# Last keys and last queries turned as full blocks of 128 rows in a top-k attention with a gated product

### What does this kernel compute?

```python
# q, k, v: (4, 8, 576, 64) fp32; x after attention: 2304 tokens x 512
scores = scale * np.matmul(q, k.transpose(0, 1, 3, 2))
kth = np.partition(scores, -32, axis=-1)[..., -32:-31]
scores = np.where(scores >= kth, scores, -1e9)
scores = scores - np.max(scores, axis=-1, keepdims=True)
attn = np.exp(scores)
attn = attn / (np.sum(attn, axis=-1, keepdims=True) + 1e-09)
x = np.matmul(attn, v)               # then heads side by side: 2304 x 512
out = ((x @ w_a) * (x @ w_b)) @ w_out    # w_a, w_b: 512 x 1536; w_out: 1536 x 512
```

### What does the change do?

The keys: every block is now turned with 128 rows. For the fifth block the lower 64 rows of `k_rows` are set to zero once, by VectorE, ahead of its other work; TensorE waits for that before its first turn. The queries: the two pairs of a tail unit lie one below the other in the 128 rows, loaded by two transfers, and are turned by one transpose; `q_loads` counts the transfers. `q_rows` loses a dimension.

```diff
--- before.py
+++ after.py
@@ -152,7 +152,7 @@
         ident = sb("ident", [P, P])
         k_rows = sb("k_rows", [P, 2, NB, 2, D])
         k_whole = sb("k_whole", [P, S])
-        q_rows = sb("q_rows", [P, QBUF, 2, 2, D])
+        q_rows = sb("q_rows", [P, QBUF, 2, D])
 
         k_t = sb("k_t", [P, KPAIRS, 2, S], fp32r)
         q_t = sb("q_t", [P, 2, 2, 6 * D], fp32r)
@@ -251,6 +251,7 @@
         s_qzero = sem("s_qzero")
         s_vpad = sem("s_vpad")
         s_keep = sem("s_keep")
+        s_kpad = sem("s_kpad")
         ld_k = [sem("ld_k0"), sem("ld_k1")]
         ld_q = [sem(f"ld_q{n}") for n in range(QBUF)]
         ld_v = [sem(f"ld_v{n}") for n in range(KB)]
@@ -314,6 +315,10 @@
 
             return 3 * (u + 1)
 
+        def q_loads(u):
+
+            return 16 * sum(len(UNITS[x][2]) for x in range(u % QBUF, u + 1, QBUF))
+
         def pairs_until(u):
             b, t, pairs, place = UNITS[u]
             return b * KB + max(pairs) + 1
@@ -353,10 +358,12 @@
                     return
                 b, t, pairs, place = UNITS[u]
                 wait(sp, qt_done, u - QBUF + 1)
-                head, w, heads = b * HEADS + 2 * pairs[0], TAIL if t == FULL else P, 2 * len(pairs)
-                sp.dma_start(q_rows[0:w, u % QBUF, 0:len(pairs), :, :].rearrange("p i h d -> p (i h) d"),
-                             q[head:head + heads, t * P:t * P + w, :].rearrange("h p d -> p h d")
-                             ).then_inc(ld_q[u % QBUF], 16)
+                w = P // len(pairs)
+                for i, p in enumerate(pairs):
+                    head = b * HEADS + 2 * p
+                    sp.dma_start(q_rows[i * w:(i + 1) * w, u % QBUF, :, :],
+                                 q[head:head + 2, t * P:t * P + w, :].rearrange("h p d -> p h d")
+                                 ).then_inc(ld_q[u % QBUF], 16)
 
             def load_v(b, p):
                 if b > 0:
@@ -482,21 +489,16 @@
                     pe.wait_ge(s_ready, 2 * min(PREP_SLOT[n] + 2, NU))
                 for to, a, z in keys_in_psum(n):
                     for b in range(a // P, -(-z // P)):
-                        w = min(P, S - b * P)
-                        last = tr(to[:, b * P - a:b * P - a + w], k_rows[0:w, n % 2, b, :, :], ident[0:w, 0:w])
+                        last = tr(to[:, b * P - a:(b + 1) * P - a], k_rows[:, n % 2, b, :, :], ident[:])
                 last.then_inc(kt_done, 1)
 
             def q_transposes(u):
                 if not unit(u):
                     return
-                wait(pe, ld_q[u % QBUF], 16 * (u // QBUF + 1))
+                wait(pe, ld_q[u % QBUF], q_loads(u))
                 wait(pe, q_copied, u)
                 wait(pe, s_ready, 2 * (u - 2) + 2)
-                w = TAIL if is_tail(u) else P
-                for at in range(0, P, w):
-                    last = mm(ps_q[:, at:at + w], q_rows[0:w, u % QBUF, at // w, :, :], ident[0:w, 0:w],
-                              is_transpose=True, start=(at == 0), stop=True, skip_group_check=True)
-                last.then_inc(qt_done, 1)
+                tr(ps_q, q_rows[:, u % QBUF, :, :], ident[:]).then_inc(qt_done, 1)
 
             def qk(u):
 
@@ -619,6 +621,7 @@
                 last.then_inc(o_done, 1)
 
             pe.wait_ge(s_ident, 2)
+            pe.wait_ge(s_kpad, 1)
             q_transposes(0)
             k_transposes(0)
             q_transposes(1)
@@ -790,7 +793,7 @@
                     act.wait_ge(w_lo_done, WCH)
                 A.copy(y[:, g % 2, :], ps_y).then_inc(y_ready, 1)
 
-            act.dma_start(q_rows[:, 0, 0, :, :], q[0:2, 0:P, :].rearrange("h p d -> p h d")).then_inc(ld_q[0], 16)
+            act.dma_start(q_rows[:, 0, :, :], q[0:2, 0:P, :].rearrange("h p d -> p h d")).then_inc(ld_q[0], 16)
             copy_q(0)
             copy_k(0)
             copy_q(1)
@@ -946,6 +949,7 @@
             V = nc.vector
             count = 1
 
+            V.memset(k_rows[TAIL:P, :, FULL, :, :], 0.0).then_inc(s_kpad, 1)
             V.memset(work[:], 0.0).then_inc(chain, 1)
             dve.wait_ge(chain, 1)
             for n in range(2):
```

### What does the profiler show before the change?

How to read it: one execution, slowest core, us unless ns; L and a number is a source line. 1 busy time by engine, 2 the same in 40 slices (tenths; PEclk the granted TensorE clock), 3 DMA queues, 4 the chain that set the end, 5 groups by cost and what they waited for, 6 DMA issues and landing times.

```text
span 835.0 us, 18438 instructions
## 1 busy us (share of the span) xinstructions
PE 789.6 (95%) x5960; PEld 685.5 (82%) x5960; DVE 745.8 (89%) x1602; ACT 659.1 (79%) x1614; POOL 507.4 (61%) x560
## 2 busy tenths in 40 slices
PE   5458899999999999999999999999999999999998
PEld 4347788888888888888888888888888888888987
DVE  6999999997999999999999999998999999999600
ACT  5788978878888888888888888887887888888732
POOL 2999976646555556665655555665655555555532
PEclk9997999999999999999999999999999999999999
DMA  6566764445554344444644343544463434343462
GB/s 165 155 183 207 221 191 118 124 128 150 158 153 128 126 128 123 120 135 132 174 134 136 120 135 112 144 135 133 127 182 119 129 125 128 126 133 114 150 224 82
DMA packets 117117, 119.16 MB, mean 143 GB/s; under 512 B 61728, under 2 KB 80160, under 8 KB 117024
## 3 DMA queue, kind: packets, MB, share of 16 engines
q1 hardware_dynamic: 116752, 117.92, 46.8%
q10 hardware_dynamic: 272, 0.07, 0.0%
HBM read 108.53 MB, written 9.44 MB: 141 GB/s over the span
## 4 chain that ended last, share of the span: by engine, by line
PE 80%; DVE 11%; ACT 3%; issue 3%; POOL 1%; DMA 1%; SPq 0%; ACTq 0%; POOLq 0%
PE ps L586 34%; PE ps L618 17%; PE ps L555 9%; PE ps L537 8%; PE ps L521 7%; DVE work L990 5%; DVE best L973 5%; PE ps L597 2%; DVE keep L1005 1%; ACT scores L737 1%; PE ps L497 1%; PE ps L486 1%; ACT scores L700 1%; DMA x_scratch<-k_t 1%; POOL scores L899 1%
## 5 line engine op out<-in xcount | busy, mean ns | idle before, releaser
L973 DVE MAX8 best<-work 128x8 f32<-128x576 f32 x432 | 307.0, 758 | 0.0
L899 POOL TENSOR_TENSOR scores<-scores,keep 128x576 f32<-128x576 f32 x144 | 207.1, 1444 | 28.0 <-ACT keep L713 26.7
L990 DVE MATCH_REPLACE8 work<-best,work 128x576 f32<-128x576 f32 x288 | 215.0, 753 | 0.0
L586 PE MATMUL ps<-w_hi,x_hi 128*128 128x384 f32 x576 | 209.9, 364 | 4.6 <-issue 2.3
L586 PE MATMUL ps<-w_hi,x_lo 128*128 128x384 f32 x576 | 194.8, 338 | 0.0
L906 POOL TENSOR_TENSOR ab<-ab 128x384 f32<-128x384 f32 x72 | 73.2, 1017 | 158.0 <-ACT ab L771 158.0
L586 PE MATMUL ps<-w_lo,x_hi 128*128 128x384 f32 x432 | 146.3, 339 | 0.0
L745 ACT COPY probs_t<-ps 128x512 f32<-128x512 f32 x144 | 81.7, 588 | 69.6 <-PE ps L537 69.4
L586 PEld LDWEIGHTS ps<-w_hi,x_hi 128*128 128x128 f32 x576 | 108.2, 188 | 30.8 <-issue 24.4
L722 ACT ACTIVATE scores<-scores,neg 128x576 f32<-128x576 f32 x144 | 114.5, 823 | 8.8 <-POOL scores L899 8.5
L737 ACT ACTIVATE scores<-scores,inverse 128x576 f32<-128x576 f32 x144 | 114.6, 798 | 1.3 <-DVE inverse L1000 1.2
(11 more groups left out here) (63 smaller groups left out, 1360.1 us busy)
## 6 DMA issues: line engine op xcount, KB each, us to landing
wo_lo<-x_scratch SPq DMA_DIRECT2D x69, 768.0 KB, 4.6
wb_lo<-x_scratch SPq DMA_DIRECT2D x70, 384.0 KB, 4.2
stage<-in_w SPq DMA_DIRECT2D x36, 256.0 KB, 3.0
x_scratch<-k_t SPq DMA_DIRECT2D x18, 256.0 KB, 2.6
q_rows<-in_q SPq DMA_DIRECT2D x71, 64.0 KB, 3.7
k_rows<-in_k SPq DMA_DIRECT2D x32, 128.0 KB, 4.7
v_rows<-in_v SPq DMA_DIRECT2D x32, 128.0 KB, 2.5
out<-stage SPq DMA_DIRECT2D x16, 256.0 KB, 4.2
```

The source lines that it names most:

```text
L586: last = mm(ps_ab[which], x[:, g % 2, kb, :], w, start=(kb == 0 and m == 0), stop=(kb == KB - 1 and m == 2))
L899: V.tensor_tensor(row, row, keep[:, j, :], ALU.add).then_inc(mask_done, 1)
L973: ins = V.max(best[:, u % 2, j, 8 * r:8 * r + 8], src)
L990: V.match_replace(out=work[:, j, :], in_to_replace=best[:, u % 2, j, 8 * r:8 * r + 8], in_values=src, imm_value=NEG).then_inc(chain, 1)
```

### How long did it take before?

| | |
|---|---|
| time, median of 3 runs | 837.31 us (837.1 to 837.36) |
| the profiled execution | 837.49 us, span 835.0 us |
| mean granted TensorE clock | 0.994 of full speed |
| TensorE matmul busy | 789.6 us, 95% |
| TensorE weight load busy | 685.5 us, 82% |
| VectorE busy | 745.8 us, 89% |
| ScalarE busy | 659.1 us, 79% |
| GpSimd busy | 507.4 us, 61% |

### What did the forecast say?

TensorE was taken to bound the kernel where the change acts; 4 x 0.36 + 4 x 0.32 + 8 x 0.13 = 3.8 us, of which 3.1 kept: 837.3 - 3.1 = 834.2 us, range 832.3 to 837.3 us.

### What happened to the run time?

About level: a run takes 0.33% less time than it did.

| | before | after |
|---|---|---|
| time, median of 7 runs each | 837.12 us (836.89 to 837.36) | 834.24 us (834.11 to 835.0) |
| ratio, 95% interval | | 0.9967 (0.9955 to 0.9978) |
| the profiled execution | 837.49 us, span 835.0 us | 834.12 us, span 831.7 us |
| mean granted TensorE clock of it | 0.994 | 0.967 |
| TensorE matmul busy | 789.6 us | 783.6 us |

The kernel became 2.9 us faster. The windows and the chain of after answer to the earlier trace rows; the columns are the same.

A forecast was written before the change was run, and what follows sets the result against it.

The forecast's parts named there:

- A slot with tail queries alone saves 0.36 us: In 4 slots, from score turns to output matmuls: a full query turn needs 1.09 us instead of 1.45, 0.36 less each.
- Where keys and tail queries both have 64-row pieces, they share one gap and save 0.32 us together: In 4 slots with keys and tail queries: 0.13 + 0.36 - 0.17 = 0.32 us less each.
- The gap of 0.17 us could return at the next load: Rival at 64-row loads: the gap is hidden drain that returns, the memset lengthens the start; about 838.0 us; slower 0.05.
- A slot with keys and full queries saves 0.13 us, eight times 1.0 us in the sum: In 8 slots, score turns to output matmuls: about 1.69 us instead of 1.82, 0.13 less each, 8 x 0.13 in all.
- VectorE may eat a part of the gain: Where VectorE, loaded some 4% below TensorE, sets the pace, it eats part of the saving; 3.1 of 3.8 us kept.
- The memset costs some tenths at the start: At the kernel's start, the memset ahead of VectorE's work and the second query load add at most some tenths of a us.

### Why the forecast of the time was right, and which of its steps were not

The change turns the last 64 keys and the last queries of two pairs as full blocks of 128 rows, and the forecast was 837.3 - 3.1 = 834.2 us; 834.24 us was measured, against 837.12 us for the kernel before. A slot here is one step of the pipeline, from its first score turn to that of the next; a tail slot is one that turns tail queries (the last 64 of the 576), a key slot one that turns keys and full queries. There are eight of each; four of the tail slots turn keys as well.

The main cause: TensorE sets the length of the eight slots of the pipeline that turn tail queries, and there the 64-row turns with the idle gap ahead of them went away. These eight slots became 2.64 us shorter by the two traces; the medians of the times lie 2.9 us apart. A second proof from the other side: three more full turns in each of these eight slots brought the kernel back to 836.93 us, from 834.24 us, and made each of them 0.31 to 0.37 us longer.

- *A slot with tail queries alone saves 0.36 us.* Right: 1.45 us became 1.09 us between the first score turn and the output matmuls, and the four slots gave 1.42 us. Of the 0.36 us one turn is 0.11 us and the other 0.25 us go with the 64-row form; four full turns took 1.42 us, two 64-row ones 1.45 us.
- *Where keys and tail queries both have 64-row pieces, they share one gap and save 0.32 us together.* The number was right: 1.94 us became 1.63 us, and the four slots gave 1.22 us. Its terms were not. The forecast added 0.13 us for the keys and took off the gap of 0.17 us as shared; the keys are worth 0.19 us by the same stretch, so what the pieces share is 0.19 + 0.36 - 0.31 = 0.24 us, and the two misses cancelled, which is luck. The saving needs both halves: with the queries alone changed the kernel took 835.28 us, with the keys alone 837.04 us against 836.92 us.
- *The gap of 0.17 us could return at the next load.* It did not: after the full turns the next load followed at once. But it does stay in the slot if any 64-row turn is left there. The Trainium skill says in "TensorEngine Tiling (Array Packing)", section Key Properties, that changing the tiling mode drains TensorE. With that rule the trace agrees: a 0.17 us gap stood ahead of each first 64-row load shown here, and none ahead of 128-row loads after 128-row ones.
- *A slot with keys and full queries saves 0.13 us, eight times 1.0 us in the sum.* This step failed twice. The size: the stretch up to the first output load went from 1.82 to 1.63 us, 0.19 us, since the forecast counted five key turns at 0.12 us each, beside its own 0.11 us for a turn, and they took 0.54 us (150.99 to 151.53 us). Up to the second output load, which the 64-row turn had delayed too, it went from 1.99 to 1.74 us, 0.25 us. And the reach: only 0.12 us of 8 x 0.25 = 2.0 us came off these slots. The sum applied TensorE's share of a long stretch (99.5 of 100 us busy, 80% of the chain of waits) to slots where TensorE is not what ends last.
- *VectorE may eat a part of the gain.* An allowance of about the right size for a wrong reason. What holds these slots is a chain: ScalarE copies the new keys, GpSimd makes their low part (1.4 us) and only then the low part of the hidden block (1.0 us), ScalarE waits for that before it copies the b product, and the copies and normalisings behind it release the next score turns. In one of them TensorE's wait grew from 0.30 to 0.57 us. The kernel before was held by the same chain: ScalarE's copy started 0.11 us after GpSimd's operation ended, with the change and without. With GpSimd's two operations exchanged the changed kernel took 832.03 us, and these eight slots lost 2.60 us; the same exchange on the kernel before gave 836.04 us and 1.11 us, and the 1.5 us between them come from the keys' full turns, which had saved them for nothing. Three extra key turns in each of the eight slots, as much work as cost 2.7 us in the tail slots, left it at 834.50 us, 0.3 us above the change.
- *The memset costs some tenths at the start.* No run shows that it did: VectorE's first search of the maxima began at 10.35 us before and at 10.46 us with the change, but at 10.31 us in the kernel with the memset and the full key turn alone, and executions differ by 0.5 us over the first 128 us.

So the time came out nearly exactly because of two errors that offset each other: the forecast counted 1.0 us for the key slots and allowed 0.7 us for VectorE, and these slots gave 0.12 us. The tail slots were forecast at 2.7 us and gave 2.64. That it came within 0.1 us is luck besides: the kernel before took 837.12 us beside the changed one and 836.92 and 836.76 us in later runs.

The Trainium skill says in "Perfetto Trace Analysis", section Optimization Strategy, that a kernel can have several regimes in which the most-contended engine changes. Here such regimes alternate slot by slot, and TensorE's busy share does not tell them apart: in the kernel before it was busy for 11.14 of 11.18 us in a tail slot (from 161.61 us) and for 11.19 of 11.19 us in a key slot (from 346.51 us). Three more full turns, some 0.33 us, made each tail slot 0.31 to 0.37 us longer, and none of the key slots by more than 0.09 us.

### What carries over to other kernels?

Count a saving per kind of slot, and only where no other chain ends at the same time. The waits of the saving engine alone do not show that: it waited 0.30 us ahead of the score turns in some key slots and not at all in others, and its 0.25 us were lost in both. What showed it was an operation of ScalarE that started 0.11 us after GpSimd's ended, whatever TensorE did. Where short turns of another row form stand in a stream of full ones, change all of one group together: a full turn cost 0.11 us, with zeros in half of its rows too, and about 0.25 us went with the 64-row form, but only once no short turn was left in the group. And when a saving gets stuck, look at the order of independent work on the engine that ends the wait: exchanging two GpSimd operations gave 2.2 us more on the changed kernel, and 0.9 us on the kernel before.

### What did the runs show of the hardware?

The mean granted clock is 0.994 in the profiled execution of the kernel before and 0.967 in that of the changed one, and the profiles put the difference in the first 80 us. Columns: us, busy us (instructions) of PE, PEld, DVE, ACT, POOL, then the granted clock; the kernel before first, then after.

```profile
0.00:40.00 40.00, 19.34 (x104) 14.56 (x105) 33.29 (x72) 25.15 (x56) 23.62 (x28) 1.00 0.62 157
40.00:80.00 40.00, 27.40 (x180) 22.55 (x178) 39.52 (x81) 31.48 (x75) 35.76 (x35) 0.87 0.66 193
```

```profile
0.00:40.00 40.00, 17.32 (x103) 13.70 (x104) 33.45 (x73) 24.81 (x56) 23.61 (x28) 0.67 0.62 157
40.00:80.00 40.00, 27.47 (x180) 22.61 (x179) 39.58 (x84) 31.98 (x77) 35.95 (x36) 0.65 0.64 194
```

Within 14 to 57 us the record says 1.00, full clock (2.4 GHz), before and 0.50, half (1.2 GHz), after. But the matmuls of one line took the same time in that stretch, in the groups by line of before and of after:

```profile
L555 PE MATMUL ps<-probs_t,v_rows 128*64 128x128 f32 x60 | 7.2, 426 | 1.9 <-ACT probs_t L747 1.9
```

```profile
L557 PE MATMUL ps<-probs_t,v_rows 128*64 128x128 f32 x60 | 7.2, 425 | 1.9 <-ACT probs_t L750 1.9
```

Over the whole execution this line's mean is 274 ns in both, so at 14 to 57 us these matmuls were slow in both, whatever clock the record names. The lower mean clock therefore stands for no lost time, the more as VectorE is the busy engine there (39.5 of 40 us from 40 to 80 us). Nor does it belong to the change: 41 later executions of the kernel before have a mean clock from 0.969 to 0.999, and the 14 of them below 0.98 took 836.82 us in the median, the 27 others 836.85 us. Why the record of before shows no half clock in this stretch stays open.
